# Three-stage retention and feed-forward kernel: another order for the first two pairs of the second feed-forward, halved output waits, scalar_tensor_tensor forms on VectorE, and another order for the splits

## What was changed

In FF2, ScalarE and VectorE work the first two pairs in a written-out order: the three bank copies of pair 1 and its first sum stand between the gates of pair 0, not behind them. `second_out` waits for the first two gates of its pair before its first half and for all four before its second half. `add_up` has a wait for the gate that read its sum before. VectorE's two-input operations in `lo_x`, `sums_of`, `mix` and the last step of `gate_of` are written as `scalar_tensor_tensor` with a multiplication by 1.0. The token splits of the next group stand at other pairs (`TOK_AT`, `MIX_AT`). In FF1, the third rounding copy of an early weight pair is made one tile earlier, and the first group's token splits stand between the last turns of FF1 and not all ahead of them.

```diff
--- before.py
+++ after.py
@@ -249,8 +249,8 @@
                     (place[:, Z1], raw[:, Z1]), (place[:, Z3], raw[:, Z3]), (place[:, Z2], raw[:, Z2]),
                     (place[:, Z4], raw[:, Z4]))
 
-        TOK_AT = (1, 2, 3, 4, 5, 6)
-        MIX_AT = (1, 2, 3, 4)
+        TOK_AT = (1, 2, 3, 5, 6, 7)
+        MIX_AT = (1, 2, 4, 5)
 
         PRODUCTS = ((A11, B11, 1), (S1, Z1, 3), (S2, Z2, 5), (A12, B21, 2), (S3, Z3, 4), (S4, B22, 2), (A22, Z4, 6))
 
@@ -625,9 +625,9 @@
                     hi_lnT(n - 2)
                 exp(n)
                 squares(n)
-                for part in range(3):
-                    if n - part in EARLY_PAIR:
-                        hi_pair(EARLY_PAIR[n - part], part)
+                for part, behind in enumerate((0, 1, 1)):
+                    if n - behind in EARLY_PAIR:
+                        hi_pair(EARLY_PAIR[n - behind], part)
                 if n in LATE_PAIRS:
                     for part in range(3):
                         hi_pair(LATE_PAIRS[n][0], part)
@@ -638,12 +638,15 @@
                             hi_pair(p, part)
                     keep_y(n // T1 - 1, 2)
                     keep_y(n // T1 - 1, 3)
-            for k in range(6):
-                hi_toks(0, k)
+            hi_toks(0, 0)
             keep_y(N1 - 2, 0)
             hi_lnT(NX - 2)
+            hi_toks(0, 1)
+            hi_toks(0, 2)
             keep_y(N1 - 2, 1)
             hi_lnT(NX - 1)
+            for k in range(3, 6):
+                hi_toks(0, k)
             keep_y(N1 - 2, 2)
             keep_y(N1 - 2, 3)
             for m in range(KM):
@@ -682,9 +685,21 @@
                     act.wait_ge(o_done, T2 * (i - 1))
                 act.activation(gs[i % 2][q][:, 0, :], gate[:, n % 2], ACT.Copy).then_inc(gate_hi, 1)
 
-            for i in range(N2 * NP):
-                for k in range(3):
-                    keep(i, k)
+            for k in range(3):
+                keep(0, k)
+            ramp_of(0, 0)
+            ramp_of(0, 1)
+            for q in range(2):
+                keep(1, q)
+                hi_gate(0, q)
+                ramp_of(0, q + 2)
+            keep(1, 2)
+            hi_gate(0, 2)
+            hi_gate(0, 3)
+            for i in range(1, N2 * NP):
+                if i > 1:
+                    for k in range(3):
+                        keep(i, k)
                 if i % NP in TOK_AT and i // NP + 1 < N2:
                     hi_toks(i // NP + 1, TOK_AT.index(i % NP))
                 ramp_of(i, 0)
@@ -742,8 +757,8 @@
             def lo_x(n):
                 j = n % 2
                 dve.wait_ge(x_hi, n + 1)
-                dve.tensor_tensor(xs[:, j, 1], acts[:, :, n * P:(n + 1) * P], xs[:, j, 0].bitcast(F32),
-                                  ALU.subtract).then_inc(x_lo, 1)
+                dve.scalar_tensor_tensor(xs[:, j, 1], acts[:, :, n * P:(n + 1) * P], 1.0, xs[:, j, 0].bitcast(F32),
+                                         ALU.mult, ALU.subtract).then_inc(x_lo, 1)
 
             dve.wait_ge(tables_in, 16)
             dve.wait_ge(first_dec, 16)
@@ -793,13 +808,17 @@
                 raw = pieces_raw[j][:, 1]
                 if which == 0:
                     dve.wait_ge(raw_in[j], 64 * (p // 2 + 1))
-                    dve.tensor_tensor(raw[:, S1], raw21[j][:], raw[:, A22], ALU.add).then_inc(made, 1)
+                    dve.scalar_tensor_tensor(raw[:, S1], raw21[j][:], 1.0, raw[:, A22], ALU.mult,
+                                             ALU.add).then_inc(made, 1)
                     dve.wait_ge(made, 4 * p + 1)
-                    dve.tensor_tensor(raw[:, S2], raw[:, S1], raw[:, A11], ALU.subtract).then_inc(made, 1)
+                    dve.scalar_tensor_tensor(raw[:, S2], raw[:, S1], 1.0, raw[:, A11], ALU.mult,
+                                             ALU.subtract).then_inc(made, 1)
                 else:
-                    dve.tensor_tensor(raw[:, S3], raw[:, A11], raw21[j][:], ALU.subtract).then_inc(made, 1)
+                    dve.scalar_tensor_tensor(raw[:, S3], raw[:, A11], 1.0, raw21[j][:], ALU.mult,
+                                             ALU.subtract).then_inc(made, 1)
                     dve.wait_ge(made, 4 * p + 2)
-                    dve.tensor_tensor(raw[:, S4], raw[:, A12], raw[:, S2], ALU.subtract).then_inc(made, 1)
+                    dve.scalar_tensor_tensor(raw[:, S4], raw[:, A12], 1.0, raw[:, S2], ALU.mult,
+                                             ALU.subtract).then_inc(made, 1)
 
             def mix(g, k):
 
@@ -819,7 +838,7 @@
                 if k in (1, 3):
                     dve.wait_ge(mixed, 4 * g + (1 if k == 1 else 2))
                 one, other, to = ((b12, b11, Z1), (b22, raw[:, Z1], Z2), (b22, b12, Z3), (b21, raw[:, Z2], Z4))[k]
-                dve.tensor_tensor(raw[:, to], one, other, ALU.subtract).then_inc(mixed, 1)
+                dve.scalar_tensor_tensor(raw[:, to], one, 1.0, other, ALU.mult, ALU.subtract).then_inc(mixed, 1)
 
             for n in range(NX):
                 early = n >= T1 and n % T1 == 1
@@ -840,9 +859,11 @@
                 for p in LATE_PAIRS.get(n, ()):
                     sums_of(p, 0)
                     sums_of(p, 1)
-            for k in range(4):
-                mix(0, k)
+            mix(0, 0)
+            mix(0, 1)
             lo_lnT(NX - 2)
+            mix(0, 2)
+            mix(0, 3)
             lo_lnT(NX - 1)
 
 
@@ -853,6 +874,9 @@
                 other = (0, 1, 2)[k]
                 dve.wait_ge(a_done, PIECES * i + product)
                 dve.wait_ge(was_kept, 3 * i + other + 1)
+                if i:
+
+                    dve.wait_ge(gate_done, 4 * (i - 1) + k + 2)
                 dve.tensor_tensor(sums[:, k, :], bank[:, 0:H2], kept[other][:], ALU.add).then_inc(summed, 1)
 
             def gate_of(i, q):
@@ -865,7 +889,7 @@
                     dve.wait_ge(gate_lo, n - 1)
                 dve.scalar_tensor_tensor(to, r, 1.0, r, ALU.min, ALU.mult).then_inc(sq2_done, 1)
                 dve.wait_ge(sq2_done, n + 1)
-                dve.tensor_tensor(to, value, to, ALU.max).then_inc(gate_done, 1)
+                dve.scalar_tensor_tensor(to, value, 1.0, to, ALU.mult, ALU.max).then_inc(gate_done, 1)
 
             def add_out(i, t):
                 m = i * T2 + t
@@ -879,16 +903,20 @@
                     dve.wait_ge(added, m - T2 + 1)
                     dve.tensor_tensor(acc[:, t, :], ps_o[m % 4], acc[:, t, :], ALU.add).then_inc(added, 1)
 
-            for i in range(N2 * NP):
-                for k in range(3):
+            for k in range(3):
+                add_up(0, k)
+            for q in range(3):
+                gate_of(0, q)
+            add_up(1, 0)
+            gate_of(0, 3)
+            for i in range(1, N2 * NP):
+                for k in range(1 if i == 1 else 0, 3):
                     add_up(i, k)
                 for q in range(4):
                     gate_of(i, q)
-                    if i:
-                        add_out(i - 1, q)
-                if i:
-                    for t in range(4, T2):
-                        add_out(i - 1, t)
+                    add_out(i - 1, q)
+                for t in range(4, T2):
+                    add_out(i - 1, t)
                 if i % NP in MIX_AT and i // NP + 1 < N2:
                     mix(i // NP + 1, MIX_AT.index(i % NP))
             for t in range(T2):
@@ -1086,9 +1114,11 @@
             def second_out(i):
                 j = i % 2
                 pe.wait_ge(o_in_ring[j], 16 * (i // 2 + 1))
-                pe.wait_ge(gate_lo, 4 * (i + 1))
                 for t in range(T2):
                     m = i * T2 + t
+                    if t % (T2 // 2) == 0:
+
+                        pe.wait_ge(gate_lo, 4 * i + (2 if t == 0 else 4))
                     if m >= 4:
 
                         pe.wait_ge(added, m - 3)
```

## The computation

```python
# retention: q, k, v are (4, 8, 576, 64)
ret = (q @ k.T / 8) * Dmat          # Dmat[r, c] = gamma_h ** (r - c) where r >= c, else 0
x = merge_heads(ret @ v)            # (2304, 512)
# FF1: w_in (512, 1024), w_out (1024, 512)
h = x @ w_in
solu = h * softmax(h)
x = layer_norm(solu) * g_ln @ w_out
# FF2: w_in (512, 2048), w_out (2048, 512)
h = x @ w_in
g = where(h >= 1, h, where(h <= -1, 0, (h + 1) ** 2 / 4))
out = g @ w_out                     # (2304, 512) float32
```

## Where the time went without the edit

| what | value |
|---|---|
| time, median of 3 (lowest to highest) | 682.93 us (682.72 to 683.0) |
| the profiled execution: its own time, its span | 684.7 us, 682.8 us |
| TensorE matmul busy (PE) | 656.5 us, 96% of the span |
| VectorE busy (DVE) | 447.7 us, 66% |
| ScalarE busy (ACT) | 269.2 us, 39% |
| GpSimd busy (POOL) | 285.8 us, 42% |
| mean granted TensorE clock | 0.988 |
| the maximum of a gate, TENSOR_TENSOR with both inputs in SBUF, L868 | 72 of 1225 ns |
| the square of a gate, SCALAR_TENSOR_TENSOR of the same size, L866 | 96 of 555 ns |
| granted clock over 300 to 305, 305 to 310, 310 to 315, 315 to 320 us | 1.00, 0.53, 0.78, 1.00 |
| granted clock over 665 to 670, 670 to 675, 675 to 683 us | 1.00, 0.66, 1.00 |
| TensorE matmul busy in 340 to 345 and in 345 to 350 us | 4.75 and 4.01 of 5 us |

### Its profile

The page is one execution under the profiler, slowest core; times in us unless marked ns, Lnnn a source line. Parts: engine busy times, 40 slices in busy tenths (PEclk is TensorE's granted clock), DMA queues, the critical chain, the costliest instruction groups (busy, mean ns, idle before and its releaser), DMA issues.

```text
span 682.8 us, 10636 instructions
## 1 busy us (share of the span) xinstructions
PE 656.5 (96%) x4086; PEld 572.7 (84%) x4086; DVE 447.7 (66%) x689; ACT 269.2 (39%) x502; POOL 285.8 (42%) x221
## 2 busy tenths in 40 slices
PE   7998999999999999969999999999999999999996
PEld 4877887887887887969989998888889999988885
DVE  5665786084183264036999777799997777777774
ACT  1352566265264156133434333343334333333330
POOL 3376156756557037222444332344444422223331
PEclk9999999999999999998999999999999999999999
DMA  8995404674764406040445554554444558544412
GB/s 329 403 408 215 125 0 167 259 267 172 267 256 170 169 10 268 0 170 7 195 174 210 209 210 185 194 238 170 169 170 175 202 185 325 212 182 170 169 62 92
DMA packets 30865, 129.03 MB, mean 189 GB/s; under 512 B 2784, under 2 KB 12000, under 8 KB 22624
## 3 DMA queue, kind: packets, MB, share of 16 engines
q1 hardware_dynamic: 30384, 128.01, 48.4%
q10 hardware_dynamic: 432, 0.36, 0.2%
HBM read 100.57 MB, written 27.79 MB: 188 GB/s over the span
## 4 chain that ended last, share of the span: by engine, by line
PE 78%; ACT 8%; DVE 7%; issue 3%; DMA 1%; POOL 1%; SPq 0%; DVEq 0%; ACTq 0%; POOLq 0%
PE psum L1099 27%; PE psum L1081 24%; PE psum L1025 13%; PE psum L994 6%; PE psum L968 3%; PE psum L932 3%; DVE solu L779 2%; ACT junk L602 2%; ACT solu L596 2%; ACT lnT L613 2%; PE psum L946 2%; PE psum L962 1%; DMA qk<-qk 1%; DVE acc L880 1%; DVE gate L866 1%
## 5 line engine op out<-in xcount | busy, mean ns | idle before, releaser
L514 POOL TENSOR_TENSOR gs<-gate,gs 128x384 fp32r<-128x384 f32 x96 | 117.6, 1226 | 250.2 <-ACT gs L683 250.2
L1099 PE MATMUL psum<-o_ring,gs 128*128 128x512 f32 x864 | 202.4, 392 | 2.3 <-issue 2.3
L1099 PEld LDWEIGHTS psum<-o_ring,gs 128*128 128x128 f32 x864 | 162.9, 189 | 35.9 <-issue 2.7
L1081 PE MATMUL psum<-toks,w_ring 128*128 128x384 f32 x1008 | 182.4, 338 | 8.0 <-ACT kept L660 5.6
L1081 PEld LDWEIGHTS psum<-toks,w_ring 128*128 128x128 f32 x1008 | 178.3, 190 | 10.7 <-ACT kept L660 5.9
L994 PE MATMUL psum<-win,xs 128*128 128x512 f32 x432 | 103.1, 393 | 0.0
L683 ACT ACTIVATE gs<-gate 128x384 fp32r<-128x384 f32 x96 | 50.4, 525 | 128.9 <-DVE gate L868 128.8
L994 PEld LDWEIGHTS psum<-win,xs 128*128 128x128 f32 x432 | 79.8, 188 | 16.0
L1025 PE MATMUL psum<-lnT,wout 128*128 128x512 f32 x384 | 88.7, 391 | 3.6 <-DVE lnT L787 3.6
L868 DVE TENSOR_TENSOR gate<-sums,gate 128x384 f32<-128x384 f32 x72 | 88.2, 1225 | 2.5
L856 DVE TENSOR_TENSOR sums<-psum,kept 128x384 f32<-128x384 f32 x72 | 39.3, 555 | 75.3 <-PE psum L1081 75.3
(11 more groups left out here) (77 smaller groups left out, 606.4 us busy)
## 6 DMA issues: line engine op xcount, KB each, us to landing
w_ring<-w_by_pair SPq DMA_DIRECT2D x24, 1792.0 KB, 8.8
o_ring<-o_by_pair SPq DMA_DIRECT2D x24, 1024.0 KB, 4.8
w_by_pair<-pieces SPq DMA_DIRECT2D x8, 1792.0 KB, 6.6
kv<-kv SPq DMA_DIRECT2D x16, 512.0 KB, 13.7
o_by_pair<-outs SPq DMA_DIRECT2D x8, 1024.0 KB, 8.5
qk<-qk SPq DMA_DIRECT2D x15, 512.0 KB, 13.6
out<-acc SPq DMA_DIRECT2D x18, 256.0 KB, 6.8
outs_raw<-w_out SPq DMA_DIRECT2D x8, 512.0 KB, 5.4
```

Of the source, the lines that this page charges most:

```text
L514: pool.tensor_tensor(gs[i % 2][q][:, 1, :], gate[:, n % 2], gs[i % 2][q][:, 0, :].bitcast(F32), ALU.subtract).then_inc(gate_lo, 1)
L1081: last = pe.matmul(bank, w_ring[j][:, w, a, k, :], toks[g % 2][:, t, b, k, :], start=(first and k == 0 and (w, t) == (0, 0)), stop=(last_o ...
L1099: last = pe.matmul(ps_o[m % 4], gs[j][q][:, x, cols], o_ring[j][:, w, c, :], start=(c == 0 and (x, w) == (0, 0)), stop=(c == 1 and x == 1))
```

## Forecast, written ahead of the run

The prediction took TensorE, at 96% of the span, to bound the kernel: 682.9 - 5.9 - 4.1 - 1.7 + 0.2 = 671.4 us. Its cases ran from near 667.5 to about 692 us, with faster by over 0.2% at 0.96.

## On the chip

Run time went down by 1.7%.

| | before | after |
|---|---|---|
| time, median of 6 (lowest to highest) | 682.99 us (682.72 to 684.18) | 671.45 us (670.76 to 671.85) |
| ratio, with its 95% interval | | 0.9827 (0.9815 to 0.984) |
| span of the profiled execution | 682.8 us | 670.0 us |
| TensorE matmul busy | 656.5 us | 649.5 us |
| mean granted TensorE clock | 0.988 | 1.0 |

The kernel is 11.5 us faster; the interval of the ratio makes that 10.9 to 12.6 us. TensorE's idle time fell from 26.3 to 20.5 us, and its busy time fell by 7.0 us with the same 4086 matmuls. Of these, 3.9 us lie in FF2, mostly clock given back behind two holes. The other 3.3 us lie in the retention stage, where the granted clock was 0.68 over 10 to 15 us and 0.66 over 55 to 60 us in the trace of before, and 1.00 throughout in the trace of after.

The account below looks back on a forecast made before the run.

Parts of the forecast that it names:

- TensorE's idle time and clock set the end: Whole kernel: only what fills TensorE's 26.3 us of idle time, or brings its clock back, moves the end.
- The hole at the start of FF2: Start of FF2: the 5.55 us wait and the low clock behind it go, 2.3 us of small waits stay; minus 5.9 us.
- The last output: End of FF2: the 2.30 us wait for the last gate and the slow 10.05 us output both go; minus 4.1 us.
- The end of FF1: Last turn of FF1: its 1.66 us wait for a low part behind the token splits goes; minus 1.7 us.
- The other form on VectorE: VectorE's two-input operations: nothing expected, as GpSimd is what costs; the 4.23 us mix and fourth-pair holes of about 1.2 us stay.
- a price for VectorE freed from GpSimd: If the form frees VectorE from GpSimd, more holes and the small waits go too: near 667.5 us; no chance given.
- The earlier weight copy: FF1: moves 1 us of ScalarE one tile earlier, delaying that tile's exp and squares by as much; plus 0.2 us.

## Looking back

### Why the prediction came out near, and the step of it that failed

The main cause of the 11.5 us is that two long waits of TensorE in FF2 went, and with each of them the low clock behind it. The part that reorders the first two pairs, alone, gave a ratio of 0.9916 (0.989 to 0.9943), 5.7 us; the part that lets an output start on two gates, alone, gave 0.993 (0.9903 to 0.9957), 4.8 us; in the traces of before and after they are worth 5.9 and 4.0 us.

**TensorE's idle time and clock set the end: right.** TensorE was busy for 96% of the span, and the forecast summed only its holes. From one stretch to the next, the changes of the two traces add up to -10.2 us outside the retention stage; the time fell by 11.5 us (10.9 to 12.6).

**The hole at the start of FF2, forecast -5.9 us: right, one of its small waits too large.** TensorE had waited 5.55 us for a bank copy of ScalarE that stood behind four gates, and the 30 matmuls behind it took 7.92 us, where 5.2 is usual. The forecast left 0.6 us for the third bank copy and 1.7 us for the second sum. The trace has waits of 0.15 and 1.65 us, the larger one for that sum, behind the first pair's last maximum, as foreseen. From the start of the first product to the first output the time fell by 5.87 us, from 22.85 to 16.98 us. That is 2.3 us more than two products of 7.32 us, as forecast, but only 1.8 us of it is waiting; the other 0.5 us lies in the matmuls around the two waits.

**The last output, forecast -4.1 us: right.** It had waited 2.30 us for four gates where it could start on two, and then took 10.05 us, not 8.20. The last two outputs now take 16.53 us, not 20.55. The clock is part of both terms, and it belongs to the holes: the granted clock read 0.53 over 305 to 310 us and 0.66 over 670 to 675 us, between the two levels of 1.2 and 2.4 GHz since a stretch can hold some of each, and 1.00 in the same places without the holes. Holes of 1.2 to 1.7 us in FF1 and FF2 left it at 1.00. What the large hole's clock costs is not one number: the 30 matmuls behind it took 6.80, 7.30, 7.52, 7.92 and 8.25 us in five traces that have it, 1.6 to 3.0 us over 5.2. The Trainium skill, page "TensorE: Matmul & The Clock Gate", Part 1, says of a kernel's start that one and the same kernel has 6, 11 or 14 slow matmuls there from run to run. The price here varies likewise, 1.6 to 3.0 us, though behind a hole in the middle and over five kernels with one trace each.

**The end of FF1, forecast -1.7 us: right in kind, a little small.** The last turn had waited 1.66 us for a low part that stood behind token splits and mixes. With it went 0.2 us more, 1.87 us in the trace; with the token splits moved between the last turns and nothing else changed, the ratio was 0.9956 (0.9938 to 0.9975), 3.0 us (1.7 to 4.2), of which the trace shows 1.84 us.

**The other form on VectorE, forecast 0: right, and the reason given, that GpSimd is what costs, held.** One square in the old trace began while GpSimd's subtraction ran and took 1.26 us, where its 96 have a mean of 0.555, in the very form that the maximum was to get. With only VectorE's operations rewritten, the ratio was 0.9993 (0.9982 to 1.0004) and the maximum took 1225 ns as before. With GpSimd's subtraction replaced by a memset the same maximum took 558 ns, also where the memset ran beside it. The Trainium skill, page "SBUF — State Buffer", section "SBUF: two separate sides", says that an operation of VectorE with two inputs from SBUF shares a port with GpSimd, and only against a GpSimd operation that reads SBUF. The traces agree for both forms: 1225 and 1234 ns beside the subtraction, 558 ns beside a memset, which reads nothing. That it is the reads, and not the arithmetic of the subtraction, no run here separates. The forecast also had a price for VectorE freed from GpSimd, near 667.5 us; its own terms give 671.4 - 2.4 - 2.3 = 666.7 us. The changed kernel with the memset took 667.12 us in one execution.

**The earlier weight copy, forecast +0.2 us: wrong; it costs 1.0 us (0.1 to 1.9) by the times and 1.6 us by the traces.** The step that failed is that the copy "moves 1 us of ScalarE from one tile to the one before, whose exp and squares it delays by as much", taken as all that it does. It was right for the chain to the hole ahead of FF1's second products, which stayed within 0.1 us (1.04 to 1.07 us, not 1.11 to 1.14). But it followed only ScalarE within two tiles. The delayed tile delays GpSimd's part of that weight pair by 0.9 us, and with it the store and the loads behind the store, the next loads by 2.0 us. At the third early pair the weights came after the copy was ready for them; a turn then waited 1.46 us. With that copy earlier and the later token splits at other pairs, and nothing else changed, the ratio was 1.0015 (1.0002 to 1.0028), +1.0 us, and the stretch of FF1 with this wait was 1.6 us longer in the trace. That the moved token splits have no share in it is read from the trace only: the wait is at 201 us, before they begin, and FF2 has no new hole.

**The forecast number, 671.4 us, against 671.45.** The closeness is partly chance. With the copy's true price the same sum gives 682.9 - 5.9 - 4.1 - 1.9 + 1.6 = 672.6 us, 1.2 us above what was timed. Where that 1.2 us lies is open. The retention stage, which is the same in all kernels, ended between 69.8 and 72.4 us in these traces, latest where its granted clock fell to 0.68 and 0.66 in two stretches of 5 us; and the clock's price at the large hole varies by 1.4 us. Either is large enough.

### What to carry to other kernels

Read a hole of the bounding engine with the matmuls that follow it: here 5.55 and 2.30 us of waiting had 2.7 and 1.85 us of low clock behind them, and the remedy was only another order, and a wait for no more than what the next matmuls read. Before an operation is rewritten to another form, look for one instance of that form beside the same neighbour; one row of 1.26 us told what 96 with a mean of 0.555 us hid. When work is moved to an earlier tile, follow what it delays to the next store and load too: the wait it caused stood 45 us later.

### What was not expected of the hardware

- GpSimd's subtraction costs VectorE nearly the whole overlap: a maximum of two inputs from SBUF took 1234 ns beside a subtraction of 128x384 on GpSimd, and 558 ns beside a memset of the same size. A mix of 128x768 that began 0.1 us behind a split of 3.52 us took 4.22 us.
- The clock's price of one and the same hole of 5.5 us varied from 1.6 to 3.0 us over five traces, while the 2.30 us hole cost 1.7 to 1.9 us in each of the five traces that have it (9.91 to 10.08 us for an output of 8.20).
